# Attention decay stage: three half buffers for the decay factors, a ScalarE relu in place of a VectorE capped halving, radians in place of turns

## The chip, the cores and the metric

The kernel runs on one core of a Trainium2 chip. The metric is device time in microseconds (us) of the whole program, the median of several runs. Engines are named as in the profile: PE is TensorE, DVE is VectorE, ACT is ScalarE, POOL is GpSimd, SP is the queue that issues most transfers.

## The reference

Three layers run one after the other: a recurrent attention with complex decays, a mixture of experts with capacity, and a second one with top-1 routing. Only the first is touched.

```python
B, H, S, D = q.shape                      # 4, 8, 768, 48
mag = np.sqrt(a_re * a_re + a_im * a_im)
scale = np.minimum(mag, 0.999) / (mag + 1e-06)
a_re_n, a_im_n = (a_re * scale, a_im * scale)
for t in range(S):
    new_re = ar * S_re - ai * S_im
    new_im = ar * S_im + ai * S_re
    kv = np.einsum('bhd,bhe->bhde', k[:, :, t], v[:, :, t])
    S_re, S_im = (new_re + kv, new_im)
    y[:, :, t] = np.einsum('bhd,bhde->bhe', q[:, :, t], S_re)
```

## The kernel before, in words

The 768 positions are cut into 6 chunks (n = 0 to 5) of 128. Within a chunk the products of decays become sums of logarithms and of angles along the chunk, so that queries and keys can be scaled by cosines and sines of the summed angle times an exponential of the summed logarithm, after which plain matrix products do the rest. Every elementwise array of a chunk is 128 partitions by 1536 columns and is worked in two halves of 768 columns (g = 0, 1; `half`, `by_tile`, `in_run`).

The elementwise work of one chunk is a stream of small stages on ACT and DVE. In the order of the data: `load_decays` (L256, SP) brings the real part into `are` and the imaginary part into `aim`; `squares` (L513, ACT) squares both, `magnitude` (L390, POOL) adds them; `log_res`, `log_mags` (ACT) take logarithms; `inverses` (L540, ACT) makes the reciprocals 1/re and 1/|a|; `halves_` (L1196, DVE) writes min(0.5 log |a|^2, log 0.999) into `t2`; `corrections` (L550, ACT) makes log(1 + 1e-6/|a|) and `log_steps` (L395, POOL) subtracts it; `tangents` (DVE: `ratio_parts` L1237 and L1164) makes the argument of the arctangent; `angles` (L559, ACT) takes the arctangent (L563) and divides it by two pi with a copy (L565); `phases` (L1168, DVE) sums the turns by a scan (L1178), rounds them to the nearest integer by adding and subtracting a large number (L1181), subtracts (L1184) and carries the last column over (L1186); `waves` (L568, ACT) takes sines; `levels` (L1189, DVE) scans the logarithms (L1193); `decays` (L583, ACT) takes exponentials; `products` (L1205, DVE: L1210, L1256, L1218) makes the four scaled arrays per half. The copies `pack` (L274, SP, L282) and `pack_sines` (L402, POOL, L409) then move these by DMA into `queries` and `keys`, laid out for the matmuls, 22 DMAs a chunk on each of the two queues.

The matrix part runs in 24 steps s (chunk s // 4, batch s % 4). Per step PE makes scores (L860), outer products and rows (L872, L887, L893); DVE multiplies the scores by a triangular mask (`mask`, L1272, twice a step) and updates the state (L1292, L1297, L1305); ACT copies keys and rows out of PSUM (L611, L619, L627). The elementwise stream of chunk n+1 is interleaved by hand with the steps of chunk n: `fill(units)` on ACT and on DVE takes so many units of the stream at fixed points of each step. An engine works in program order, so a unit whose input is late holds all that stands behind it.

The loads of decays stand on the same queue as the copies. `pack(n, 1)` ends with both halves of chunk n+2, behind all 22 copies of chunk n:

```python
if g == 1 and a == 2 and n + 2 < NC:
    for one in range(2):
        load_decays(n + 2, one)
```

The two halves of `are` and `aim` are single buffers: a half may be loaded once `ratio_parts` of the chunk before has read it. The first chunk, and on ACT the squares, logarithms and reciprocals of the second, run ahead of step 0 without interleaving. Behind step 23 come the experts, which take the rest of the program (from about 262 us of the span on).

## Time and profile before

| | us |
|---|---|
| median of 3 runs | 859.66 |
| lowest and highest of the 3 | 857.15, 862.06 |
| span of the profiled execution, from its first to its last instruction | 877.7 |
| PE busy | 744.6 (85%) |
| DVE busy | 466.8 (53%) |
| ACT busy | 320.2 (36%) |
| POOL busy | 216.0 (25%) |

For the profiled execution the page gives the span only; its time outside the profiler stands nowhere by itself, and the span is 18.0 us above the median of the plain runs. Shares of busy time are means over the attention stage (about the first 262 us, where PE, DVE and ACT all work) and the expert stages (where PE is busy nearly throughout). In the first 262 us DVE is busy for 231.0 us, ACT for 205.3, PE for 187.6.

### The profile page before, as it was taken

The numbers are of one execution on the slowest core, as the hardware profiler recorded it, in microseconds if no ns is written. First come the engines' busy times: TensorE is split into PE (matmuls) and PEld (weight loads), VectorE is DVE, ScalarE is ACT, GpSimd is POOL, SyncE is SP. The second block draws the span as 40 slices with busy tenths as digits, with TensorE's granted clock in tenths as the row PEclk, the third lists the DMA queues.
The fourth block names the chain that finished last, engine by engine and source line by source line (L and its number), as shares of the span: only waits on it lengthen the run. The fifth ranks groups of instructions, "written<-read, shape, count | busy, mean of one in ns | idle before, by whom it ended". The sixth has DMA issues, their size and how long they took to land.

```text
span 877.7 us, 15041 instructions
## 1 busy us (share of the span) xinstructions
PE 744.6 (85%) x5483; PEld 554.5 (63%) x5483; DVE 466.8 (53%) x1248; ACT 320.2 (36%) x589; POOL 216.0 (25%) x280
## 2 busy tenths in 40 slices
PE   0086988899984279999999999999869999999997
PEld 0075978888883245555565655566536788877885
DVE  6979999999945746555464646463303500000000
ACT  7889898987611011111112121112111222222221
POOL 0345564745251010201111111112612210000000
PEclk9999899888986569997999999999969999999999
DMA  8294966868451313222140505063332899988991
GB/s 284 61 275 99 274 154 219 189 214 215 118 138 28 116 57 111 89 75 97 33 166 28 171 28 171 28 243 127 124 104 80 307 362 372 322 310 301 326 325 59
DMA packets 93100, 149.24 MB, mean 170 GB/s; under 512 B 21781, under 2 KB 70577, under 8 KB 92272
## 3 DMA queue, kind: packets, MB, share of 16 engines
q1 hardware_dynamic: 65584, 116.12, 39.8%
q0 software_dynamic: 11328, 23.80, 9.4%
q10 hardware_dynamic: 16128, 8.52, 3.5%
q8 instruction: 37, 0.61, 0.3%
q14 instruction: 23, 0.19, 0.1%
HBM read 112.58 MB, written 19.93 MB: 151 GB/s over the span
## 4 chain that ended last, share of the span: by engine, by line
PE 64%; DVE 12%; issue 6%; DMA 5%; SPq 5%; ACT 5%; another core or an unknown queue 1%; POOL 1%; ACTq 0%; DVEq 0%; POOLq 0%
PE bank L975 15%; PE bank L988 14%; PE bank L1093 9%; PE bank L1102 9%; PE bank L927 6%; SPq L282 5%; DMA arena<-in_a_im 3%; PE bank L860 2%; PE bank L1012 2%; DMA arena<-sorted 2%; PE bank L964 1%; DVE arena L1178 1%; DMA arena<-arena 1%; PE bank L1001 1%; DVE arena L1193 1%
## 5 line engine op out<-in xcount | busy, mean ns | idle before, releaser
L975 PE MATMUL bank<-arena 128*128 128x384 f32 x384 | 145.7, 514 | 0.0
L988 PE MATMUL bank<-arena 128*128 128x384 f32 x384 | 142.1, 505 | 0.0
L860 PE MATMUL bank<-arena 96*128 96x224 f32 (+1 forms) x384 | 89.5, 397 | 16.6 <-ACT arena L611 9.6
L1093 PEld LDWEIGHTS bank<-arena 128*128 128x128 f32 x816 | 94.1, 192 | 5.4 <-ACT arena L767 0.9
L1093 PE MATMUL bank<-arena 128*128 128x128 f32 x816 | 94.7, 275 | 0.7 <-ACT arena L767 0.7
L1102 PE MATMUL bank<-arena 128*128 128x384 f32 x272 | 93.4, 486 | 0.0
L860 PEld LDWEIGHTS bank<-arena 96*128 96x128 f32 x384 | 79.9, 228 | 21.0 <-issue 14.7
L409 POOL DMA_DIRECT2D arena<-arena x129 | 72.0, 569 | 81.9 <-DVE arena L1218 76.5
L988 PEld LDWEIGHTS bank<-arena 128*128 128x128 f32 x384 | 69.1, 193 | 34.7
L975 PEld LDWEIGHTS bank<-arena 128*128 128x128 f32 x384 | 68.6, 194 | 35.1 <-issue 3.0
L1671 DVE SCALAR_TENSOR_TENSOR arena<-bank,arena 128x384 f32<-128x384 f32 x17 | 10.5, 616 | 148.9 <-PE bank L1102 148.9
L707 ACT ACTIVATE arena<-bank 128x384 f32<-128x384 f32 x64 | 31.4, 491 | 135.1 <-PE bank L975 132.2
L475 POOL DMA_INDIRECT arena<-rows,arena x24 | 24.9, 1038 | 221.8 <-DVE arena L1456 216.6
L767 ACT ACTIVATE arena<-bank 128x128 f32<-128x128 f32 x136 | 35.8, 277 | 83.2 <-PE bank L1093 82.4
L1102 PEld LDWEIGHTS bank<-arena 128*128 128x128 f32 x272 | 49.1, 190 | 27.0
L927 PEld LDWEIGHTS bank<-arena 128*15 128x15 bf16 x1344 | 37.4, 88 | 38.6 <-DVE arena L1474 31.5
L927 PE MATMUL bank<-arena 128*15 128x8 bf16 x1344 | 43.0, 167 | 15.9 <-DVE arena L1474 15.9
L497 POOL DMA_INDIRECT out<-arena x17 | 16.7, 984 | 160.1 <-DVEq L1675 139.2
L836 PE MATMUL bank<-arena,ends_sb 128*96 128x12 f32 x20 | 3.3, 276 | 57.0 <-DMA arena<-arena 57.0
L1481 DVE TENSOR_REDUCE arena<-bank 15x1 f32<-15x8 f32 x56 | 8.6, 154 | 77.1 <-PE bank L927 77.1
L700 ACT COPY arena<-bank 128x384 f32<-128x384 f32 x24 | 11.5, 479 | 99.4 <-PE bank L964 89.3
L1218 DVE TENSOR_TENSOR arena<-arena 128x768 f32<-128x768 f32 x48 | 43.8, 954 | 0.8
(266 smaller groups left out, 1160.9 us busy)
## 6 DMA issues: line engine op xcount, KB each, us to landing
arena<-in_moe_w SPq DMA_DIRECT2D x50, 1536.0 KB, 7.7
arena<-arena POOLq DMA_DIRECT2D x47, 144.0 KB, 3.6
arena<-arena SPq DMA_DIRECT2D x46, 144.0 KB, 3.7
arena<-in_v SPq DMA_DIRECT2D x6, 1024.0 KB, 10.0
arena<-in_a_re SPq DMA_DIRECT2D x12, 384.0 KB, 4.3
arena<-in_a_im SPq DMA_DIRECT2D x12, 384.0 KB, 4.9
arena<-in_q SPq DMA_DIRECT2D x12, 384.0 KB, 6.6
arena<-in_k SPq DMA_DIRECT2D x12, 384.0 KB, 7.4
```

Of the source, the lines that this page charges most:

```text
L282: sp.dma_start(dst, src).then_inc(ev(f"packed{g}"), 16)
L409: pool.dma_start(dst, src).then_inc(ev(f"sines_packed{g}"), 16)
L475: pool.indirect_dma_start(out=xe[p][:, t * DM:(t + 1) * DM], out_offset=None, in_=rows1, in_offset=bass.IndirectOffsetOnAxis(ap=toks_i[:, ...
L707: act.activation(hT[n % 2][:, f * CAP:(f + 1) * CAP], pP[f % 2][:, 0:CAP], ACT.Relu)\
L767: act.activation(hT[p][:, f * P:(f + 1) * P], slot_hidden[f % 4][:, 0:P], ACT.Relu).then_inc(ev("relu2"), 1)
L860: mm = pe.matmul(bank[i][:, to:to + width], keys[p][0:SD, j * KW + e * P:j * KW + (e + 1) * P], queries[p][0:SD, from_:from_ + width], sta ...
L927: mm = pe.matmul(search_bank[0:TH, counts_at:counts_at + E], cmp_[:, n * TH:(n + 1) * TH], co[:, n * E:(n + 1) * E], start=(n == 0), stop= ...
L975: mm = pe.matmul(pP[f % 2][:, 0:CAP], w1_sb[p][:, kt * FF + f * P:kt * FF + (f + 1) * P], xeT[p][:, kt * CAP:(kt + 1) * CAP], start=(kt == ...
L988: mm = pe.matmul((pY, pKV)[m % 2][:, 0:DM], hT[p][:, f * CAP + t * P:f * CAP + (t + 1) * P], w2_sb[p][:, f * DM:(f + 1) * DM], start=(f == ...
L1093: mm = pe.matmul(slot_hidden[f % 4][:, 0:P], w1_sb[p][:, kt * FF + f * P:kt * FF + (f + 1) * P], xeT[p][:, kt * P:(kt + 1) * P], start=(kt ...
L1102: mm = pe.matmul((pY, pKV)[p][:, 0:DM], hT[p][:, f * P:(f + 1) * P], w2_sb[p][:, f * DM:(f + 1) * DM], start=(f == 0), stop=(f == FT - 1))
L1218: dve.tensor_tensor(by_tile(dst, g), by_tile(src, g), in_run(cs, g) if wave is cs else by_tile(sn, g), ALU.mult)\
```

## The change

1. The two halves of `are` and `aim` become a ring of three half buffers (`spare` is the third; the old array `t1` goes). Half g of chunk n uses place (2n + g) mod 3. Half 0 of chunk n+3 is loaded behind q, k and v of chunk n+1, which is ahead of the copies of chunk n+1; half 1 of chunk n+2 stays at the end of the copies of chunk n. The arrival semaphores are split by parity of the chunk.
2. `halves_` on DVE goes. ACT makes relu(log 0.999 - 0.5 log |a|^2), in `inverses`, ahead of each exponential, and `log_steps` adds; `levels` subtracts in its scan, so the sign is turned there. The logarithm in `corrections` now works in place in `mg` and takes 1/0.999 as a bias.
3. The copy of ACT that divided the angle by two pi goes; the scan sums radians. The rounding writes an int32 array (`turns`, the storage of `sn`) by a multiplication, and the reduction multiplies and subtracts in one instruction that reads int32. The carry is a multiplication.
4. The squared imaginary part goes to `en` (for chunk 1 to `keys[1]`); ACT therefore waits for copies in `squares` and for `mag2` in `decays`.
5. Table sets are named by hand: one set with both exponential and logarithm serves `inverses` and `corrections`, so the load between them goes (5 loads a chunk become 4).
6. The units of DVE's stream drop from 24 to 22 a chunk, and the two units ahead of step 0 go.

```diff
@@ -90,6 +90,8 @@
         ident = sb("ident", [P, P], F32)
         ucum = sb("ucum", [P, P], F32)
         half_pi = sb("half_pi", [P, 1], F32)
+        cap_log = sb("cap_log", [P, 1], F32)
+        cap_inverse = sb("cap_inverse", [P, 1], F32)
...
         RUN = P + 2
-        are, aim, qn, kn, t1, mg, ep, en, sn = (at(W) for _ in range(9))
+        are, aim, spare, qn, kn, mg, ep, en, sn = (at(W) for _ in range(9))
...
         at_end = at(TILES)
         gate = at(HALF // P * RUN, BF16)
+        turns = sn.bitcast(I32)
...
+        def re_of(n, g):
+            return (half(are, 0), half(are, 1), half(spare, 0))[(2 * n + g) % 3]
+
+        def im_of(n, g):
+            return (half(aim, 0), half(aim, 1), half(spare, 1))[(2 * n + g) % 3]
+
+        def tiles_of(piece):
+            return piece.rearrange("p (j t) -> p j t", t=P)
...
+        def im_squared(n):
+            return keys[1] if n == 1 else en
...
             def load_decays(n, g):
                 cols = slice(g * HALF, (g + 1) * HALF)
-                if n >= 1:
-                    sp.wait_ge(ev("ratio_parts"), 2 * (2 * (n - 1) + g + 1))
-                sp.dma_start(half(are, g), a_re[n, :, cols]).then_inc(ev(f"decays_in{g}"), 16)
-                sp.dma_start(half(aim, g), a_im[n, :, cols]).then_inc(ev(f"decays_in{g}"), 16)
+                arrived = ev(f"decays_in{n % 2}{g}")
+                if 2 * n + g >= 3:
+                    sp.wait_ge(ev("ratio_parts"), 2 * (2 * n + g - 2))
+                sp.dma_start(re_of(n, g), a_re[n, :, cols]).then_inc(arrived, 16)
+                sp.dma_start(im_of(n, g), a_im[n, :, cols]).then_inc(arrived, 16)
...
                     if g == 1 and a == 2 and n + 2 < NC:
-                        for one in range(2):
-                            load_decays(n + 2, one)
+                        load_decays(n + 2, 1)
...
+            load_decays(2, 0)
             for n in range(NC):
                 for g in range(2):
                     pack(n, g)
@@ -304,6 +320,8 @@
                     for g in range(2):
                         load_qk(n + 1, g)
                     load_v(n + 1)
+                if n + 3 < NC:
+                    load_decays(n + 3, 0)
...
+            link(pool.memset(cap_log[:, :], LN_CAP))
+            link(pool.memset(cap_inverse[:, :], 1.0 / 0.999))
...
                 pool.wait_ge(ev("squared"), 2 * (2 * (n - 1) + g + 1))
                 pool.wait_ge(ev("carried"), 2 * (n - 1) + g + 1)
-                pool.tensor_tensor(half(mg, g), half(mg, g), half(t1, g), ALU.add).then_inc(ev("mag2"), 1)
+                pool.tensor_tensor(half(mg, g), half(mg, g), half(im_squared(n), g), ALU.add).then_inc(ev("mag2"), 1)
...
                 pool.wait_ge(ev("tangent"), 2 * n + 2)
-                pool.wait_ge(ev("halved"), 2 * n + g + 1)
+                pool.wait_ge(ev("shortfall"), 2 * n + g + 1)
                 pool.wait_ge(ev("corrections"), 2 * n + g + 1)
-                pool.tensor_tensor(in_run(t2, g), in_run(t2, g), by_tile(t1, g), ALU.subtract).then_inc(ev("log_steps"), 1)
...
 
                 for g in range(2):
-                    act.wait_ge(ev(f"decays_in{g}"), 32 * (n + 1))
-                    act.wait_ge(ev("halved"), 2 * (n - 1) + g + 1)
+                    act.wait_ge(ev(f"decays_in{n % 2}{g}"), 32 * (n // 2 + 1))
                     act.wait_ge(ev("log_steps"), 2 * (n - 1) + g + 1)
-                    act.activation(half(mg, g), half(are, g), ACT.Square).then_inc(ev("squared"), 1)
-                    act.activation(half(t1, g), half(aim, g), ACT.Square).then_inc(ev("squared"), 1)
+                    if n >= 2:
+                        act.wait_ge(ev(f"packed{g}"), PACKS * (n - 1))
+                    act.activation(half(mg, g), re_of(n, g), ACT.Square).then_inc(ev("squared"), 1)
+                    act.activation(half(im_squared(n), g), im_of(n, g), ACT.Square).then_inc(ev("squared"), 1)
                     yield
...
             def log_res(n):
 
+                act.preload_act_table_set("natural_log")
                 for g in range(2):
-                    act.wait_ge(ev(f"decays_in{g}"), 32 * (n + 1))
...
             def inverses(n):
 
+                act.preload_act_table_set("natural_log_exp_and_others")
                 for g in range(2):
                     act.wait_ge(ev("log_re"), 2 * n + g + 1)
                     act.activation(in_run(t3, g), in_run(t3, g), ACT.Exp, scale=-1.0).then_inc(ev("recips"), 1)
                     yield
                 for g in range(2):
                     act.wait_ge(ev("log_mag"), 2 * n + g + 1)
-                    act.activation(half(t1, g), half(mg, g), ACT.Exp, scale=-0.5).then_inc(ev("inverted"), 1)
+                    if n == 0:
+                        act.wait_ge(ev("runs_cleared"), 2)
+                    act.activation(in_run(t2, g), by_tile(mg, g), ACT.Relu, scale=-0.5, bias=cap_log[:, 0:1])\
+                       .then_inc(ev("shortfall"), 1)
+                    act.activation(half(mg, g), half(mg, g), ACT.Exp, scale=-0.5).then_inc(ev("inverted"), 1)
                     yield
 
             def corrections(n):
 
                 for g in range(2):
                     act.wait_ge(ev("inverted"), 2 * n + g + 1)
-                    act.activation(half(t1, g), half(t1, g), ACT.Ln, scale=1e-6, bias=1.0).then_inc(ev("corrections"), 1)
+                    act.activation(half(mg, g), half(mg, g), ACT.Ln, scale=1e-6 / 0.999, bias=cap_inverse[:, 0:1]).then_inc(ev("corrections"), 1)
...
                 for g in range(2):
                     act.wait_ge(ev("tangent"), 2 * n + g + 1)
                     act.activation(in_run(cs, g), in_run(cs, g), ACT.Arctan, scale=-1.0).then_inc(ev("angles"), 1)
-                    act.wait_ge(ev("angles"), 2 * n + g + 1)
-                    act.activation(in_run(cs, g), in_run(cs, g), ACT.Copy, scale=1.0 / TWO_PI).then_inc(ev("in_turns"), 1)
...
             def decays(n):
 
...
                         act.wait_ge(ev(f"packed{g}"), PACKS * n)
                     act.activation(by_tile(ep, g), in_run(t2, g), ACT.Exp).then_inc(ev("decayed"), 1)
                     yield
+                    if 1 <= n < NC - 1:
+                        act.wait_ge(ev("mag2"), 2 * (n + 1) + g + 1)
                     act.activation(by_tile(en, g), in_run(t2, g), ACT.Exp, scale=-1.0).then_inc(ev("decayed"), 1)
...
                 for g in range(2):
                     u = 2 * n + g
-                    dve.wait_ge(ev("in_turns"), u + 1)
+                    dve.wait_ge(ev("angles"), u + 1)
...
                     dve.tensor_tensor_scan(all_runs(t3, g), gate, all_runs(cs, g), 0.0, ALU.mult, ALU.add)                       .then_inc(ev("scanned"), 1)
                     dve.wait_ge(ev("scanned"), u + 1)
                     yield
-                    dve.tensor_scalar(by_tile(sn, g), in_run(t3, g), MAGIC, MAGIC, ALU.add, ALU.subtract).then_inc(ev("rounded"), 1)
+                    dve.tensor_scalar(by_tile(turns, g), in_run(t3, g), 1.0 / TWO_PI, None, ALU.mult).then_inc(ev("rounded"), 1)
                     dve.wait_ge(ev("rounded"), u + 1)
                     yield
-                    dve.tensor_tensor(in_run(t3, g), in_run(t3, g), by_tile(sn, g), ALU.subtract).then_inc(ev("reduced"), 1)
+                    dve.scalar_tensor_tensor(in_run(t3, g), in_run(t3, g), 1.0 / TWO_PI, by_tile(turns, g), ALU.mult, ALU.subtract)\
+                       .then_inc(ev("reduced"), 1)
                     dve.wait_ge(ev("reduced"), u + 1)
-                    dve.tensor_copy(by_run(cs, g)[:, :, 1], by_run(t3, g)[:, :, RUN - 1]).then_inc(ev("carried"), 1)
+                    dve.tensor_scalar(by_run(cs, g)[:, :, 1], by_run(t3, g)[:, :, RUN - 1], TWO_PI, None, ALU.mult).then_inc(ev("carried"), 1)
                     yield
 
             def levels(n):
 
                 for g in range(2):
                     dve.wait_ge(ev("log_steps"), 2 * n + g + 1)
-                    dve.tensor_tensor_scan(all_runs(t2, g), gate, all_runs(t2, g), 0.0, ALU.mult, ALU.add).then_inc(ev("levels"), 1)
-                    yield
-
-            def halves_(n):
-
-                for g in range(2):
-                    dve.wait_ge(ev("log_mag"), 2 * n + g + 1)
-                    if n >= 1:
-                        dve.wait_ge(ev("decayed"), 2 * (2 * (n - 1) + g + 1))
-                    dve.tensor_scalar(in_run(t2, g), by_tile(mg, g), 0.5, LN_CAP, ALU.mult, ALU.min).then_inc(ev("halved"), 1)
+                    dve.tensor_tensor_scan(all_runs(t2, g), gate, all_runs(t2, g), 0.0, ALU.mult, ALU.subtract).then_inc(ev("levels"), 1)
...
-                    dve.wait_ge(ev("halved"), g + 1)
+                    dve.wait_ge(ev("shortfall"), g + 1)
                     dve.wait_ge(ev("corrections"), g + 1)
-                    dve.tensor_tensor(in_run(t2, g), in_run(t2, g), by_tile(t1, g), ALU.subtract).then_inc(ev("log_steps"), 1)
+                    dve.tensor_tensor(in_run(t2, g), in_run(t2, g), by_tile(mg, g), ALU.add).then_inc(ev("log_steps"), 1)
...
                 yield from products(n)
-                if n + 1 < NC:
-                    yield from halves_(n + 1)
...
             set_units(1)
-            for stage in (tangents(0), halves_(0)):
-                for _ in stage:
-                    pass
+            for _ in tangents(0):
+                pass
...
             def all_waves():
-                yield from halves_(1)
                 for n in range(1, NC):
                     yield from chunk_waves(n)
...
             for s in range(STEPS):
-                first, second, third = ((4, 0, 4), (0, 4, 2), (0, 2, 2), (0, 4, 2))[s % B]
-                if s == 0:
-                    fill(2)
+                first, second, third = ((4, 0, 4), (0, 4, 2), (0, 2, 2), (0, 4, 0))[s % B]
                 if s < STEPS - B:
```

Three places in the order of the instructions. First the SP queue, behind the copies of chunk 0 (names: `in_a_re` and `in_a_im` are the decays, `in_q`, `in_k`, `in_v` the inputs, `arena<-arena` a copy). Before, from the last two copies on:

```order
L282 DMA arena<-arena 48x6x128
L282 DMA arena<-arena 16x2x128
L260 DMA arena<-in_a_re 128x768 [waits ratio_parts]
L261 DMA arena<-in_a_im 128x768
L260 DMA arena<-in_a_re 128x768 [waits ratio_parts]
L261 DMA arena<-in_a_im 128x768
L267 DMA arena<-in_q 128x768 [waits sines_packed0]
L268 DMA arena<-in_k 128x768
L267 DMA arena<-in_q 128x768 [waits sines_packed1]
L268 DMA arena<-in_k 128x768
L273 DMA arena<-in_v 128x2048
L282 DMA arena<-arena 32x2x128 [waits products]
```

And in the change:

```order
L298 DMA arena<-arena 48x6x128
L298 DMA arena<-arena 16x2x128
L276 DMA arena<-in_a_re 128x768 [waits ratio_parts]
L277 DMA arena<-in_a_im 128x768
L283 DMA arena<-in_q 128x768 [waits sines_packed0]
L284 DMA arena<-in_k 128x768
L283 DMA arena<-in_q 128x768 [waits sines_packed1]
L284 DMA arena<-in_k 128x768
L289 DMA arena<-in_v 128x2048
L276 DMA arena<-in_a_re 128x768 [waits ratio_parts]
L277 DMA arena<-in_a_im 128x768
L298 DMA arena<-arena 32x2x128 [waits products]
```

One half of the decays stands where two stood, and another half now stands behind v and ahead of the next copies.

Second ACT, chunk 3's reciprocals up to the arctangents, between two copies out of PSUM. Before:

```order
L543 ACT_TABLE_LOAD
L543 ACTIVATE arena<-arena 128x6x128 [waits log_re] x2
L619 COPY arena<-bank 128x512 [waits x_ready,rows_ready]
L627 COPY x_rows<-bank 128x416 [waits rows_stored1,logits_taken,x_ready]
L547 ACTIVATE arena<-arena 128x768 [waits log_mag] x2
L554 ACT_TABLE_LOAD
L554 ACTIVATE arena<-arena 128x768 [waits inverted] x2
L556 ACT_TABLE_LOAD
L634 DMA rows<-x_rows 512x1x96 [waits x_taken]
```

And in the change:

```order
L563 ACT_TABLE_LOAD
L566 ACTIVATE arena<-arena 128x6x128 [waits log_re] x2
L647 COPY arena<-bank 128x512 [waits x_ready,rows_ready]
L655 COPY x_rows<-bank 128x416 [waits rows_stored1,logits_taken,x_ready]
L572 ACTIVATE arena<-arena,cap_log 128x6x128 [waits log_mag]
L574 ACTIVATE arena<-arena 128x768
L572 ACTIVATE arena<-arena,cap_log 128x6x128 [waits log_mag]
L574 ACTIVATE arena<-arena 128x768
L581 ACTIVATE arena<-arena,cap_inverse 128x768 [waits inverted] x2
L583 ACT_TABLE_LOAD
```

The table load between the exponentials and the logarithms is gone, two activations with `cap_log` have come between.

Third DVE, from the last products of chunk 1 to the masks of step 4. Before:

```order
L1218 TENSOR_TENSOR arena<-arena 128x768 [waits scaled] x2
L1202 TENSOR_SCALAR arena<-arena 128x6x128 [waits decayed,log_mag] x2
L1312 TENSOR_REDUCE lg<-x_rows 128x8 [waits x_taken]
L1240 TENSOR_TENSOR arena<-arena 128x768 [waits recips]
L1241 TENSOR_TENSOR arena<-arena 128x6x128
L1164 SCALAR_TENSOR_TENSOR arena<-arena 128x6x128 [waits ratio_parts]
L1240 TENSOR_TENSOR arena<-arena 128x768 [waits recips]
L1241 TENSOR_TENSOR arena<-arena 128x6x128
L1164 SCALAR_TENSOR_TENSOR arena<-arena 128x6x128 [waits ratio_parts]
L1279 COPY arena<-bank 96x32 [waits scores]
L1272 TENSOR_TENSOR arena<-bank,ucum 128x512 [waits rows_ready,scores] x2
```

And in the change:

```order
L1238 TENSOR_TENSOR arena<-arena 128x768 [waits scaled] x2
L1330 TENSOR_REDUCE lg<-x_rows 128x8 [waits x_taken]
L1260 TENSOR_TENSOR arena<-arena 128x768 [waits recips]
L1261 TENSOR_TENSOR arena<-arena 128x6x128
L1192 SCALAR_TENSOR_TENSOR arena<-arena 128x6x128 [waits ratio_parts]
L1260 TENSOR_TENSOR arena<-arena 128x768 [waits recips]
L1261 TENSOR_TENSOR arena<-arena 128x6x128
L1192 SCALAR_TENSOR_TENSOR arena<-arena 128x6x128 [waits ratio_parts]
L1297 COPY arena<-bank 96x32 [waits scores]
L1290 TENSOR_TENSOR arena<-bank,ucum 128x512 [waits rows_ready,scores] x2
```

The pair of L1202 is gone; the factors of the next chunk and the masks follow the products directly.

## Rows read from the trace of the kernel before

**Rows 1.** The chain that ended last, by line (page, part 4)

```profile
PE bank L975 15%; PE bank L988 14%; PE bank L1093 9%; PE bank L1102 9%; PE bank L927 6%; SPq L282 5%; DMA arena<-in_a_im 3%; PE bank L860 2%; PE bank L1012 2%; DMA arena<-sorted 2%; PE bank L964 1%; DVE arena L1178 1%; DMA arena<-arena 1%; PE bank L1001 1%; DVE arena L1193 1%
```

**Rows 2.** Windows: stretch, length, busy of PE, PEld, DVE, ACT, POOL, clock, DMA

```profile
73.25:111.15 37.90, 33.47 (x265) 31.12 (x263) 36.27 (x51) 33.83 (x47) 22.89 (x26) 0.86 0.77 216
111.15:150.79 39.64, 34.55 (x300) 32.30 (x300) 38.58 (x54) 34.83 (x50) 22.62 (x26) 0.91 0.71 206
150.79:190.29 39.50, 34.36 (x300) 32.37 (x300) 37.23 (x54) 35.12 (x50) 22.63 (x26) 0.91 0.73 207
190.29:230.15 39.86, 35.72 (x300) 33.88 (x300) 38.44 (x53) 33.29 (x48) 15.48 (x24) 0.87 0.63 166
```

**Rows 3.** Waits, 73.25 to 230.15 us: total us, times, longest

```profile
ACT arena L519 <- DMA arena<-in_a_im: 8.4, 6, 2.0
...
DVE arena L1272 <- PE bank L860: 2.1, 2, 1.4
DVE arena L1210 <- ACT arena L588: 0.9, 2, 0.5
```

**Rows 4.** Timeline of the SP queue: start, us, line, transfer, count

```profile
152.81 13.98 SPq L282 DMA_DIRECT2D arena<-arena  x15
...
172.18 0.59 SPq L260 DMA_DIRECT2D arena<-in_a_re  x1
```

**Rows 5.** Timeline of DVE: start, us, line, operation, idle before

```profile
131.75 1.27 DVE L1272 TENSOR_TENSOR arena<-bank,ucum 128x512 f32<-128x512 f32 x2
...
133.53 2.02 DVE L1305 TENSOR_TENSOR arena<-arena 96x384 f32<-96x384 f32 x1
...
164.62 1.20 DVE L1202 TENSOR_SCALAR arena<-arena 128x768 f32<-128x768 f32 x2
...
173.47 0.69 DVE L1272 TENSOR_TENSOR arena<-bank,ucum 128x512 f32<-128x512 f32 x1 [1.38 <-PE bank L860]
...
211.90 1.27 DVE L1272 TENSOR_TENSOR arena<-bank,ucum 128x512 f32<-128x512 f32 x2
```

**Rows 6.** Timeline of PE at the first scores of three chunks

```profile
126.64 4.88 PE L860 MATMUL bank<-arena 96*128 96x224 f32 x16
...
165.94 0.82 PE L836 MATMUL bank<-arena,ends_sb 128*96 128x12 f32 x4 [2.91 <-DMA arena<-arena]
...
167.88 5.55 PE L860 MATMUL bank<-arena 96*128 96x224 f32 x16
...
207.94 3.27 PE L860 MATMUL bank<-arena 96*128 96x224 f32 x16
```

**Rows 7.** Windows over two of these scores (columns as in rows 2)

```profile
165.90:173.50 7.60, 7.56 (x31) 7.13 (x32) 6.15 (x10) 6.74 (x9) 4.32 (x7) 0.57 0.80 189
206.90:211.20 4.30, 4.30 (x32) 4.30 (x31) 4.23 (x6) 4.23 (x6) 1.79 (x4) 1.00 0.88 226
```

**Rows 8.** Groups by shape on DVE: busy us, mean ns, idle before

```profile
L1184 DVE TENSOR_TENSOR arena<-arena 128x768 f32<-128x768 f32 x12 | 11.5, 959 | 0.4
...
L1181 DVE TENSOR_SCALAR arena<-arena 128x768 f32<-128x768 f32 x12 | 6.7, 560 | 0.4
...
L1443 DVE TENSOR_TENSOR arena<-arena,lane 128x768 bf16<-128x768 int32 x28 | 26.9, 960 | 1.0
```

**Rows 9.** Groups by shape on ACT, first 262 us

```profile
L565 ACT ACTIVATE arena<-arena 128x768 f32<-128x768 f32 x12 | 10.1, 844 | 0.4
...
L554 ACT ACT_TABLE_LOAD x6 | 7.7, 1283 | 0.1
```

**Rows 10.** Timelines ahead of step 0, of ACT and of DVE

```profile
20.03 0.84 ACT L565 ACTIVATE arena<-arena 128x768 f32<-128x768 f32 x1
...
20.93 1.78 DVE L1178 TENSOR_TENSOR_SCAN arena<-arena 128x780 f32<-128x780 bf16 x1
```

**Rows 11.** Timelines of POOL and ACT at the second sum of squares

```profile
184.24 5.33 POOL L393 TENSOR_TENSOR arena<-arena 128x768 f32<-128x768 f32 x1 [3.58 <-DVE arena L1186]
...
192.17 0.84 ACT L590 ACTIVATE arena<-arena 128x768 f32<-128x768 f32 x1
```

23 lines of the change are left out of this document (13 added, 10 removed).

## The prediction

> **What bounds the kernel now.** I read the chain that ended last, then windows, then the waits of single engines, then timelines. The chain says how much of the program the change can touch: its large shares are matmul lines of the experts; of the lines touched it names the SP queue's copies (L282, 5%) and the landing of `a_im` (3%) [rows 1]. Eight per cent of 877.7 us is 70 us, and read alone it would say that the loads behind the copies pace the attention. The windows say otherwise. They run from the first product of one chunk (L1256) to that of the next: 37.9, 39.6, 39.5 and 39.9 us, and DVE is busy for 36.3, 38.6, 37.2 and 38.4 of them, ACT for some 34, PE for some 35 [rows 2]. A chunk is bounded by DVE as far as DVE never waits.
>
> Two engines do wait. ACT waits for `a_im` 8.4 us in six waits, at most 2.0 each [rows 3]. But of ACT's lateness only 0.9 us reaches DVE, in two waits at the products. DVE's other wait is 2.1 us for PE's scores at the first masks of a chunk, 1.4 us of it in one place [rows 3]. There the mask at 173.47 stood for scores that began at 167.88, and PE itself had stood 2.91 us for the copies (165.94) [rows 5, 6]. That is a second ring: products, copies, scores, masks, scans, products. It is about as long as DVE's work, so what is taken from DVE's work while the copies travel pays only until the mask meets the scores.
>
> **The change part by part.** The sum is made against the profiled execution (span 877.7). Its attention stage, 262 us, is taken to shorten by as many us in plain runs, so I subtract from their median of 859.66; the 18.0 us between the two stay as they are.
>
> *The pair of L1202.* From its start at 164.62 to the next row of DVE are 1.13 us, in each of five chunk streams, while the copies travel [rows 5]; in the stage ahead of step 0, about as much again, twice. What of it counts depends on the mask that follows. Chunk by chunk:
> - Stretch 73 to 111: the mask already waits (2.1 in all less the 1.38 at 173.47 leaves some 0.7 here) [rows 3, 5]: 0.
> - 111 to 151: the scores end at 126.64 + 4.88 = 131.52; the second mask of the pair at 131.75 starts 0.62 later than the first, at about 132.37 [rows 5, 6]. Slack 0.85, so 0.85 of the 1.13 counts.
> - 151 to 190: the mask waits 1.38: 0.
> - 190 to 230: the scores end at 207.94 + 3.27 = 211.21, the second mask starts at about 212.52, slack 1.3 [rows 5, 6]: 1.13 counts.
> - Sum 1.98.
>
> *Contention behind it.* In the stretch from 111 the state update at 133.53 took 2.02 us with 384 elements, where a two-operand instruction of 768 takes 0.96 [rows 5, 8]; POOL adds log steps at that moment. POOL's add comes 1.13 earlier and the update 0.85 earlier, so some 0.27 less of it overlaps: 0.27.
>
> *The two copies of ACT for two relus.* Each copy takes 0.844 [rows 9], a relu over the same shape is taken as the same. Busy time stays; the place changes. Ahead of step 0 the copy at 20.03 stands right before the scan at 20.93, with nothing to cover it [rows 10]. The relus go where the table load of 1.28 goes away [rows 9]: two of at most 0.844, against 1.283, so `corrections` starts between 0 and 0.4 us later than it did. The scan is then held by the arctangent of half 0 or by the last log step on DVE, which without L1202 ends one instruction earlier. Bounds of the gain: 0.84, the copy, and 0.44, the copy less those 0.4. I take the upper one, since activations in a row overlap a little, so that two cost less than twice 0.844 and the load's 1.283 has its own gap on top. The two small memsets more on POOL end before the first decays land. The pair of L1202 ahead of the second chunk lies in front of a mask that waits for scores: 0 more.
>
> *The load ahead, and one table load less.* Half 0 of the squares finds its data landed; half 1 is issued first behind the copies (172.18) instead of third [rows 4]. ACT gets back up to 2.0 us of wait and 1.28 us of table load per chunk. What of it is on the path is DVE's wait for ACT: 0.9 in all [rows 3]. The rest ends as ACT waiting for masks. Term 0.9.
>
> *int32 and radians.* The rounding (L1181) is one of 768 elements at 0.560, the plain two-operand rate is 0.959 [rows 8]. No row has an instruction of this width that writes int32; bounds: 0.56 (same instruction, another type of the same size) and 0.96 (one element at a time). I take 0.56, the row with the same line, shape and byte counts. VectorE reads int32 of 768 columns in 0.960, as fast as f32 [rows 8], so the reduction, now two operations in one instruction, stays at 0.96. The carry covers six columns: 0. The Trainium skill, in "VectorE: DVE Perf Modes", section "What auto-detection actually checks", makes the double rate for one source depend on where tensors lie and on their outermost dimension, not on int32 or f32; by that rule the int32 write stays at 0.56, and without it the rival below would weigh more.
>
> *New waits.* (a) `squares` of half g waits for copies of the chunk before last; for half 1 these are the copies that its own load stood behind already: 0. (b) `decays` waits for POOL's second sum, which started at 184.24 and took 5.33, until 189.57; the exponential that now waits started at 192.17, and ACT's earlier arrival still meets the masks of that step first [rows 11]. Bounds 0 and 1 us of ACT time, which nothing on DVE needs: 0. (c) The load of half 0 of chunk n+3 waits on the SP queue for factors that DVE makes before the first masks; behind it stand only copies that start 15 us and more later [rows 4]: 0. From the end of the copies on the queue is shorter by two transfers and longer by two behind v: 0.
>
> Sum: 1.98 + 0.27 + 0.85 + 0.9 = 4.0 us. **859.7 - 4.0 = 855.7 us.**
>
> **The rivals.**
> (A) *The copies land earlier too.* If they do, DVE's 2.1 us for scores go, and the pairs of L1202 in the stretches with 0 count: 2 x 1.13, and the 0.28 left in the second: 4.6 more, 851.1 us. For it: chain and ACT's waits both name this queue [rows 1, 3], and 15 copies took 13.98 us, 0.93 each [rows 4], so there is room. Against: no load shared the queues with the copies before either.
> (B) *A slower PE at the scores.* The 16 matmuls of first scores took 5.55 us at a granted clock of 0.57 and 3.27 at 1.00 [rows 6, 7]: mostly the level of 1.2 GHz there, 2.4 here. The slow ones came behind a PE that had stood for the copies. Let the one full-clock case fall as well: the scores end 2.28 later, past the mask by 1.0 plus 0.4 for the matmuls ahead of them, so that stretch loses 1.4 instead of gaining 1.13: 858.2 us.
> (C) *The int32 write drops to one element at a time.* 12 instructions of 0.96 instead of 0.56, all behind the masks and on DVE's path: +4.8, 860.5 us, slower than before. It decides from 0.56 + 4.0/12 = 0.89 us on.
> (D) *ScalarE was the wrong engine.* If ACT paces, each relu costs its 0.84 against the 0.60 of the old instruction on DVE (1.20 for two [rows 5]): 12 x 0.24 = 2.9, and no gain is left: 862.6 us. Against: ACT stands idle some 4.5 us of a 39.5 us stretch [rows 2] and loses a table load. The Trainium skill, "ScalarE: Activation LUTs", section "Rules for kernel authors", says to do relu on VectorE; by that rule this edit is a loss, and the trace disagrees since DVE is the fuller engine.
> (E) *The ring does not do what it says.* Only one half is loaded ahead; the other still ends behind 22 copies. If ACT's wait merely moves to half 1, the 0.9 goes: 856.6 us, inside the forecast's own range.
>
> **How the numbers follow.** Chances: the forecast with E 0.52, A 0.22, B 0.12, C 0.09, D 0.03, anything else slower 0.02. The forecast's own range is 853.5 to 857.7. The range reaches down just below A and up to about B and most of C: 850.5 to 860.3; it leaves out the far side of A, D and the end of C. What a measurement of this kernel can tell from no change is about 0.5%, 4.3 us: faster means below 855.4. The forecast lies 0.3 above that line, so of its 0.52 I count 0.22 as faster, with A 0.44. Slower means above 864.0: of D and the rest 0.04, and 0.02 for C together with B, in all 0.06. Same is what is left, 0.50.
>
> **What would show each step.** In the changed profile: the group of L1209 at 0.56 (C at 0.96); ACT's wait for `a_im` close to zero, or all of it at half 1 (E); DVE's wait for ACT at L1230 gone; DVE's wait for PE's scores larger than 2.1 us, about 4 to 5 us, since DVE comes to the masks earlier (A if it is below 2); the scan of chunk 0 at about 20.1 instead of 20.93; the stretch from product to product shorter by 0, 1.7, 0.4 and 1.1 us; the granted clock at the fourth first scores still 1.00 (B below 0.8). The forecast is wrong if the stretches shorten by over 2 us each, or if one grows.

## The result, and the profile after

The changed kernel takes 847.94 us (six runs, 846.92 to 849.76) against 858.5 of the kernel before beside it (six runs): ratio 0.9892, 95% interval 0.9864 to 0.992, so 1.1% faster. In two later groups of runs it took 848.97 (ratio 0.9912, 0.988 to 0.9944) and 849.97 (0.9932, 0.9912 to 0.9952). The gain is 6 to 10.6 us where 4.0 was forecast, and the time lies below the range given (850.5 to 860.3).

The windows of the four stretches after, from first product to first product, with the columns of [rows 2]:

```profile
71.79:109.41 37.62, 33.93 (x267) 31.68 (x265) 34.98 (x49) 32.58 (x46) 22.59 (x26) 0.85 0.75 217
109.41:147.32 37.91, 34.31 (x300) 32.32 (x300) 36.13 (x51) 34.85 (x51) 22.60 (x26) 0.91 0.75 216
147.32:185.23 37.91, 34.28 (x300) 32.31 (x300) 36.82 (x51) 34.28 (x49) 22.59 (x26) 0.91 0.69 195
185.23:222.99 37.76, 34.27 (x300) 32.38 (x300) 36.37 (x51) 31.07 (x45) 15.44 (x24) 0.91 0.65 175
```

They are shorter by 0.28, 1.73, 1.59 and 2.10 us, where 0, 1.7, 0.4 and 1.1 were forecast, and now nearly equal. The attention stage ends 7.7 us earlier in this pair of profiles (262.98 for 270.64). The span fell by more, 877.7 to 847.2, but the rest is in the experts, which the change leaves alone: they took 607.1 us in the first profile of before, and 585 to 588 in each of the first four profiles of the experiments below. So the first profile was off by some 20 us there; the sum was rightly made on the attention stage alone.

Waits after, from 71 to 223 us (compare [rows 3]):

```profile
DVE arena L1290 <- PE bank L888: 4.5, 4, 1.8
...
ACT arena L639 <- DVE arena L1290: 10.2, 7, 4.4
...
ACT arena L540 <- DMA arena<-in_a_im: 1.6, 2, 1.2
```

ACT's wait for `a_im` fell from 8.4 to 1.6, its wait for DVE's masks rose from 5.3 to 10.2, and DVE's wait for ACT is gone. Gone too is a third wait of DVE in the kernel before, which [rows 3] does not list: the state update waited for PE in the fourth stretch.

```profile
198.53 0.55 DVE L1297 TENSOR_TENSOR arena<-bank,arena 96x384 f32<-96x384 f32 x1 [0.91 <-PE bank L872]
```

DVE waits *longer* for scores than before, 4.5 for 2.1 (about 4 to 5 was forecast), and yet each stretch is shorter. The DVE timeline behind the first masks of the second stretch shows why (start, us, line, operation, idle before):

```profile
128.91 0.68 DVE L1290 TENSOR_TENSOR arena<-bank,ucum 128x512 f32<-128x512 f32 x1
130.85 0.69 DVE L1290 TENSOR_TENSOR arena<-bank,ucum 128x512 f32<-128x512 f32 x1 [1.27 <-PE bank L888]
131.46 0.54 DVE L1315 TENSOR_TENSOR arena<-bank,arena 96x384 f32<-96x384 f32 x1
132.04 0.66 DVE L1323 TENSOR_TENSOR arena<-arena 96x384 f32<-96x384 f32 x1
132.63 1.77 DVE L1206 TENSOR_TENSOR_SCAN arena<-arena 128x780 f32<-128x780 bf16 x1
```

and POOL beside it, after and then before (the same columns):

```profile
128.97 3.31 POOL L420 TENSOR_TENSOR arena<-arena 128x768 f32<-128x768 f32 x2 [2.19 <-DVE arena L1192]
136.33 1.83 POOL L413 TENSOR_TENSOR arena<-arena 128x768 f32<-128x768 f32 x1 [4.05 <-DVE arena L1215]
```

```profile
131.82 3.31 POOL L400 TENSOR_TENSOR arena<-arena 128x768 f32<-128x768 f32 x2 [3.28 <-DVE arena L1164]
```

The scan of the kernel before at the same place (DVE):

```profile
135.48 1.77 DVE L1178 TENSOR_TENSOR_SCAN arena<-arena 128x780 f32<-128x780 bf16 x1
```

Before, the update started at 133.53 and took 2.02 [rows 5]: POOL's two adds ran from 131.82 to 135.13, and the scan came at 135.48, 24.33 us behind the first product. After, the adds start where DVE's tangents end, 1.1 us sooner counted from the first product; they end at 132.28, the update soon behind them, and the scan starts at 132.63, 23.22 behind the first product. The mask waited 1.27 us for scores in between and nothing was lost: with no wait the update would have stood behind POOL instead (after_busy12, below, shows this).

The four gains divide as follows. In the second and third stretch the scan comes 1.11 us earlier, in the fourth 2.10: 1.1 of the add and 1.0 of the wait at 198.53. DVE's two waits for ACT, 0.5 and 0.4 us, stood at the ends of the second and the third, and the rest is 0.1 each. In the first stretch no update stands behind these masks; the scan comes at 22.9 us in both profiles, in the changed kernel behind a wait of 1.77 for scores, and little is gained. In the third stretch of the kernel before, scores and add ended together: behind the mask that waited, the update took its 0.56, and the scan came at 24.34 all the same. There the add alone could not have given 1.11. The first scores ended sooner too, 20.7 us behind the first product instead of 22.6.

Smaller steps, by groups of instructions (busy us, mean ns, idle before):

```profile
L1212 DVE SCALAR_TENSOR_TENSOR arena<-arena 128x768 f32<-128x768 f32 x12 | 11.5, 958 | 0.4
L1209 DVE TENSOR_SCALAR arena<-arena 128x768 int32<-128x768 f32 x12 | 6.7, 560 | 0.4
L572 ACT ACTIVATE arena<-arena,cap_log 128x768 f32<-128x768 f32 x12 | 11.2, 932 | 0.0
```

The int32 write stays at 0.560 [rows 8]. The relu takes 0.93, not the copy's 0.84. Ahead of step 0 (ACT, then DVE, as in [rows 10]; the second block is of the kernel before):

```profile
19.41 1.58 ACT L590 ACTIVATE arena<-arena 128x768 f32<-128x768 f32 x2
...
20.28 1.78 DVE L1206 TENSOR_TENSOR_SCAN arena<-arena 128x780 f32<-128x780 bf16 x1 [0.37 <-ACT arena L590]
```

```profile
18.25 1.02 DVE L1202 TENSOR_SCALAR arena<-arena 128x768 f32<-128x768 f32 x2
19.19 1.82 DVE L1248 TENSOR_TENSOR arena<-arena 128x768 f32<-128x768 f32 x2
```

The scan comes 0.65 earlier, between the 0.44 and 0.84 given, but not for the reason given. In the kernel before it stood behind DVE's own pair and log steps as much as behind ACT's copy: it shows no idle time before it. The pair gave 0.94 on DVE, the two relus and the missing copy decide that ACT is now 0.37 late. Last, windows over the first scores of the second stretch, the second scores right behind, and the first scores of the fourth stretch (columns as in [rows 2]):

```profile
124.54:130.81 6.27, 6.27 (x19) 5.69 (x20) 4.97 (x7) 5.28 (x7) 4.08 (x7) 0.51 0.88 212
131.53:134.74 3.21, 3.21 (x21) 3.18 (x19) 3.14 (x5) 2.49 (x5) 0.76 (x1) 1.00 0.98 302
200.30:206.24 5.94, 5.94 (x19) 5.43 (x20) 5.04 (x7) 4.66 (x6) 3.75 (x6) 0.54 0.83 205
```

The first scores are now on the level of 1.2 GHz (granted 0.51 and 0.54), behind a PE that stood for the copies (8.5 us in four waits, at most 3.1), in the fourth stretch too; the second ones follow 0.7 us behind at the level of 2.4 GHz.

### The profile page after: what moved, and what is told of

The parts are those of the page before. It is cut to its first block, busy times and chain, and to the rows that moved or that the text cites. A ratio compares the mean times of both kernels' runs of the same rounds, so it can differ in the third digit from the quotient of the medians.

```text
span 847.2 us, 15017 instructions
## 1 busy us (share of the span) xinstructions
PE 737.7 (87%) x5483; PEld 551.2 (65%) x5483; DVE 458.8 (54%) x1236; ACT 313.5 (37%) x583; POOL 215.5 (25%) x282
## 4 chain that ended last, share of the span: by engine, by line
PE 68%; DVE 15%; DMA 6%; SPq 5%; issue 4%; ACT 2%; POOL 1%; POOLq 0%; DVEq 0%; ACTq 0%
PE bank L1003 16%; PE bank L1016 14%; PE bank L1121 9%; PE bank L1130 9%; PE bank L888 6%; SPq L298 5%; PE bank L955 4%; DMA arena<-arena 2%; DVE arena L1206 2%; DMA arena<-sorted 2%; DVE arena L1222 2%; PE bank L1040 2%; PE bank L992 1%; DVE arena L1212 1%; PE bank L1029 1%
## 5 line engine op out<-in xcount | busy, mean ns | idle before, releaser
L1003 PE MATMUL bank<-arena 128*128 128x384 f32 x384 | 143.8, 509 | 0.0
L1016 PE MATMUL bank<-arena 128*128 128x384 f32 x384 | 139.8, 499 | 0.0
L888 PE MATMUL bank<-arena 96*128 96x224 f32 (+1 forms) x384 | 92.5, 407 | 11.5 <-ACT arena L639 5.2
L1130 PE MATMUL bank<-arena 128*128 128x384 f32 x272 | 93.4, 486 | 0.0
L888 PEld LDWEIGHTS bank<-arena 96*128 96x128 f32 x384 | 82.6, 235 | 15.8 <-issue 9.6
L1016 PEld LDWEIGHTS bank<-arena 128*128 128x128 f32 x384 | 68.4, 191 | 34.7
L735 ACT ACTIVATE arena<-bank 128x384 f32<-128x384 f32 x64 | 31.4, 491 | 130.3 <-PE bank L1003 130.3
L955 PEld LDWEIGHTS bank<-arena 128*15 128x15 bf16 x1344 | 37.4, 88 | 36.5 <-DVE arena L1488 32.5
L517 POOL DMA_INDIRECT out<-arena x17 | 16.7, 982 | 161.0 <-DVEq L1689 140.3
```

What stands on the lines that cost most here:

```text
L735: act.activation(hT[n % 2][:, f * CAP:(f + 1) * CAP], pP[f % 2][:, 0:CAP], ACT.Relu)\
L888: mm = pe.matmul(bank[i][:, to:to + width], keys[p][0:SD, j * KW + e * P:j * KW + (e + 1) * P], queries[p][0:SD, from_:from_ + width], sta ...
L955: mm = pe.matmul(search_bank[0:TH, counts_at:counts_at + E], cmp_[:, n * TH:(n + 1) * TH], co[:, n * E:(n + 1) * E], start=(n == 0), stop= ...
L1003: mm = pe.matmul(pP[f % 2][:, 0:CAP], w1_sb[p][:, kt * FF + f * P:kt * FF + (f + 1) * P], xeT[p][:, kt * CAP:(kt + 1) * CAP], start=(kt == ...
L1016: mm = pe.matmul((pY, pKV)[m % 2][:, 0:DM], hT[p][:, f * CAP + t * P:f * CAP + (t + 1) * P], w2_sb[p][:, f * DM:(f + 1) * DM], start=(f == ...
L1130: mm = pe.matmul((pY, pKV)[p][:, 0:DM], hT[p][:, f * P:(f + 1) * P], w2_sb[p][:, f * DM:(f + 1) * DM], start=(f == 0), stop=(f == FT - 1))
```

## The experiments

All runs, the median of each beside its ratio to the kernel before in the same group. Medians of different groups are compared below; the kernel before itself had medians of 855.9 to 858.5 in its groups, so a difference between groups is sure only to some 2 us. "Stretches" are the four from the second first product on, from one profiled execution; "scan" is the start of the first scan behind the first masks, in us behind the first product of the second and third of them.

| kernel | us | ratio, 95% | stretches | scan |
|---|---|---|---|---|
| before, profile of the front | 859.66 | | 37.90, 39.64, 39.50, 39.86 | 24.33, 24.34 |
| after, profile above | 847.94 | 0.9892, 0.9864 to 0.992 | 37.6, 37.9, 37.9, 37.8 | 23.22, 23.23 |
| before_again | 859.35 | 1.0008, 0.9978 to 1.0039 | 42.6, 39.8, 42.1, 38.9 | 24.33, 24.33 |
| before_relu | 864.56 | 1.0073, 1.0039 to 1.0107 | 41.3, 42.4, 39.5, 38.2 | 23.23, 23.72 |
| before_radians | 855.93 | 0.9992, 0.9963 to 1.0021 | 39.8, 40.0, 41.5, 38.9 | 24.33, 24.42 |
| after_loads_back | 855.24 | 0.9971, 0.9947 to 0.9995 | 39.1, 40.3, 39.5, 37.9 | 23.32, 24.74 |
| after_again | 848.97 | 0.9912, 0.988 to 0.9944 | 37.1, 37.9, 37.9, 37.8 | 23.22, 23.22 |
| after_third | 849.97 | 0.9932, 0.9912 to 0.9952 | 37.0, 39.2, 38.7, 37.8 | 23.79, 24.04 |
| after_pair_back | 853.47 | 0.9955, 0.9932 to 0.9977 | 38.3, 39.2, 39.2, 39.0 | 24.47, 24.47 |
| after_table_back | 850.84 | 0.9937, 0.9913 to 0.996 | 37.0, 38.1, 37.9, 37.8 | 23.44, 23.23 |
| after_busy1 | 848.45 | 0.9904, 0.9867 to 0.9941 | 37.5, 38.9, 38.1, 37.7 | 24.19, 23.37 |
| after_busy12 | 851.92 | 0.9945, 0.9918 to 0.9972 | 38.1, 38.1, 38.0, 37.8 | 23.22, 23.32 |
| after_short_add | 847.99 | 0.9902, 0.9868 to 0.9936 | 37.3, 37.4, 38.4, 36.5 | 21.96, 21.96 |
| after_busy12_short_add | 848.93 | 0.991, 0.9878 to 0.9942 | 36.9, 38.3, 37.0, 36.5 | 23.06, 21.97 |
| loads_back_keys_first | 859.93 | 1.0025, 1.0001 to 1.0048 | 38.7, 41.3, 42.7, 37.8 | 24.58, 26.25 |
| loads_back_short_mag | 855.23 | 0.9972, 0.9945 to 1.0 | 40.3, 40.1, 41.1, 37.8 | 23.23, 26.56 |
| after_act_late | 854.85 | 0.9948, 0.9916 to 0.9981 | 38.5, 38.2, 38.4, 37.8 | 23.23, 23.23 |
| after_pool_late | 851.83 | 0.9926, 0.9896 to 0.9957 | 39.2, 37.8, 40.4, 36.3 | 21.76, 24.38 |
| after_pool_split | 850.06 | 0.9909, 0.9876 to 0.9941 | 38.4, 38.0, 38.0, 37.7 | 22.45, 22.46 |
| after_two_tables | 847.33 | 0.9897, 0.9877 to 0.9916 | 38.7, 39.9, 39.7, 37.8 | 23.24, 25.01 |

after_again and after_third are the changed kernel once more, expected at 846 to 850 us; both times came. Of after_again it was also expected that every first group of scores takes 5.9 to 6.3 us; they took 5.8, 6.1, 5.8 and 3.3.

**The parts.** The kernel before once more, unchanged:

> The kernel before, unchanged, profiled once more. First theory (the trace of before is typical): the memset that opens the expert stages (L1391) starts at 270.6 us within 1, the five stretches from product to product are 40.1, 37.9, 39.6, 39.5 and 39.9 within 0.5, and the last copy of half 0 lands 14 to 15 us behind the first product. Rival (the 2 us by which the copies land sooner in the changed kernel are chance): here too they land 13.2 to 13.7 us behind it in most chunks, and the opening is 1 to 3 us earlier. The expert stages (opening to end) took 607.1 us in that trace and 584.2 in the changed kernel's; if that is a trait of the one execution, they take 585 to 598 here.

The first theory fell: the expert stages open at 275.2 us, and the stretches are 42.6, 39.8, 42.1 and 38.9. The experts took 588 us.

The relu part alone (relu on ScalarE, the table load in front of the corrections kept), its main lines:

```diff
-    dve.tensor_scalar(in_run(t2, g), by_tile(mg, g), 0.5, LN_CAP, ALU.mult, ALU.min)
...
+    act.activation(in_run(t2, g), by_tile(mg, g), ACT.Relu, scale=-0.5, bias=cap_log[:, 0:1])
...
```

> The kernel before with part 2 alone: the pair of L1202 gone from DVE, relu on ACT, the ACT table load kept between the exponentials and the logarithms. DVE theory: the stretches shorten by 0 to 1.9 us as in the changed kernel, in all 4 to 5 us of its 7.7. Rival (ACT and its loads pace): ACT gets 1.7 us of work more per chunk with nothing taken off, waits for a_im stay at 8 us or more, and the stage ends within 1 us of before or later.

Radians and int32 turns alone:

```diff
-    act.activation(in_run(cs, g), in_run(cs, g), ACT.Copy, scale=1.0 / TWO_PI)
...
-    dve.tensor_scalar(by_tile(sn, g), in_run(t3, g), MAGIC, MAGIC, ALU.add, ALU.subtract)
+    dve.tensor_scalar(by_tile(turns, g), in_run(t3, g), 1.0 / TWO_PI, None, ALU.mult)
...
```

> The kernel before with part 3 alone: the ACT copy of the angles gone, radians, int32 rounding. DVE theory: DVE's work is the same, so only the 0.85 us ahead of step 0 and at most 0.9 us of waits for ACT come: the opening of the expert stages 1 to 2 us earlier. Rival (ACT paces): 1.7 us less ACT work per chunk shortens each stretch by 1 us or more, 5 us in all. The int32 rounding takes 0.56 us.

The changed kernel with both halves loaded behind the copies:

```diff
-                        load_decays(n + 2, 1)
+                        for one in range(2):
+                            load_decays(n + 2, one)
...
-            load_decays(2, 0)
...
-                if n + 3 < NC:
-                    load_decays(n + 3, 0)
```

> The changed kernel with both halves of the decays loaded behind the copies again, as before (the ring's storage stays). DVE theory: ACT waits for a_im about 6 to 9 us again, DVE hardly notices, the opening of the expert stages stays within 0.7 us of the changed kernel's 263.0. Rival (the load ahead is what pays, or what lets the copies land sooner): the opening is 2 us or more later, and the last copy of half 0 lands 14 to 15 us behind the first product again.

Without the load ahead 5.3 to 7.3 us of the gain are gone, by the three medians of the changed kernel. Radians alone do nothing that can be measured; ahead of step 0 too they move nothing, the scan being at 21.08 us, directly behind DVE's own work. Relu alone is *slower*, although its scan in the second stretch comes 1.1 us earlier. About 1.8 us of this stand ahead of step 0: from ScalarE's second table load (11.28 us) to the first product of chunk 0 are 24.4 us instead of 22.55. For the rest the trace offers a candidate and no proof: ScalarE comes to the keys copies of the first step at 22.5 to 23.4 us behind the first product instead of 22.25 to 22.8 in before_again, and TensorE's next scores wait for these, but the four stretches together are no longer than in before_again (161.4 for 163.4). The Trainium skill, "ScalarE: Activation LUTs", section "Rules for kernel authors", would have relu on VectorE; for this part alone the time agrees. The whole change with this work back on VectorE and off ScalarE was not run.

The profile of before_again shows what a long stretch is made of, 42.1 us here. Windows over the first scores, the gap behind, the second scores and the work behind these:

```profile
169.65:174.61 4.96, 4.96 (x20) 4.61 (x20) 4.93 (x7) 4.46 (x5) 2.80 (x6) 0.66 0.94 217
174.61:177.90 3.29, 0.87 (x8) 0.70 (x8) 3.22 (x7) 2.25 (x5) 2.15 (x2) 0.93 0.74 133
177.93:184.24 6.31, 6.31 (x18) 5.68 (x19) 5.63 (x7) 3.21 (x6) 2.26 (x2) 0.50 0.96 332
184.40:187.80 3.40, 3.40 (x26) 3.28 (x27) 1.58 (x3) 1.87 (x5) 0.52 (x1) 0.50 1.06 412
```

and its timelines of PE and DVE:

```profile
177.92 6.32 PE L860 MATMUL bank<-arena 96*128 96x224 f32 x16 [2.45 <-ACT arena L611]
```

```profile
184.28 0.69 DVE L1272 TENSOR_TENSOR arena<-bank,ucum 128x512 f32<-128x512 f32 x1 [0.61 <-PE bank L860]
186.78 0.55 DVE L1297 TENSOR_TENSOR arena<-bank,arena 96x384 f32<-96x384 f32 x1 [1.81 <-PE bank L872]
```

PE stood 2.45 us for ScalarE's keys copy, and the second scores then ran at a granted clock of 0.50, the level of 1.2 GHz: 6.31 us for 3.21. DVE pays 2.4 us, and its wait names PE alone. ScalarE's lateness is in there, one engine removed.

**The pair.** Two idle instructions put where VectorE's pair stood:

```diff
                 yield from products(n)
+                if n + 1 < NC:
+                    for g in range(2):
+                        dve.tensor_scalar(by_tile(sn, g), by_tile(sn, g), 1.0, 0.0, ALU.mult, ALU.add)
...
```

> The changed kernel with two instructions of 0.56 us (half of sn over itself) put where VectorE's pair of L1202 stood, in each of the four stretches. Theory 1 (the scan behind the first masks starts when GpSimd's second log-step add ends, and this add starts behind VectorE's tangents): tangents, both adds and the scan 1.1 us later in every stretch, whether the mask waits or not: scan 24.3 us behind the first product instead of 23.2, 852.5 to 854.5 us. Theory 2 (the record's: the pair counts only where the mask does not wait for scores): 849 to 851, the waits of VectorE for scores smaller by what is added.

DVE and POOL in its second stretch:

```profile
133.01 2.02 DVE L1327 TENSOR_TENSOR arena<-arena 96x384 f32<-96x384 f32 x1
134.96 1.77 DVE L1206 TENSOR_TENSOR_SCAN arena<-arena 128x780 f32<-128x780 bf16 x1
```

```profile
131.30 3.31 POOL L420 TENSOR_TENSOR arena<-arena 128x768 f32<-128x768 f32 x2 [3.33 <-DVE arena L1192]
```

The scan is back at 24.47 and the stretches at 39.2, 39.2 and 39.0: 1.2 us more in each of these three, as wide as the pair is here, and the first is 0.7 to 1.2 longer. That is 4.4 to 4.9 us in the four stretches; the median is 4.5 above that of after_again (3.5 and 5.5 above the other two; the interval of the ratio overlaps a little with that of after_again). In the changed kernel the masks of these three stretches waited 1.27, 0.57 and 0.87 us for scores, here they wait for none. By the prediction's rule (the pair counts only where the mask does not wait) 1.2 us more would have cost 0, 0.6 and 0.3; they cost 1.2 each time, and the rule falls.

**The add that holds the update.** POOL's second add cut to 128 of 768 columns; the other columns of that half keep their level without the correction:

```diff
-  pool.tensor_tensor(in_run(t2, g), in_run(t2, g), by_tile(mg, g), ALU.add)
+  tiles = slice(0, 1) if g == 1 else slice(0, TILES // 2)
+  pool.tensor_tensor(in_run(t2, g)[:, tiles, :], in_run(t2, g)[:, tiles, :], by_tile(mg, g)[:, tiles, :], ALU.add)
...
```

> The changed kernel with GpSimd's second log-step add cut to 128 of 768 columns (the other columns of that half keep their level without the correction). Theory 1 (the state update is held by this add): the update behind the first masks takes 0.55 us instead of 1.1 to 2.0, the scan starts at 22.8 instead of 23.2 where the mask waited for scores to 21.0 and at 21.9 where it did not: 1 to 3 us less in all, 845 to 848. Theory 2 (the update is long for another reason): update 1.1 and more, 848 to 850.

DVE, then POOL:

```profile
131.00 0.75 DVE L1325 TENSOR_TENSOR arena<-arena 96x384 f32<-96x384 f32 x1
131.68 1.77 DVE L1208 TENSOR_TENSOR_SCAN arena<-arena 128x780 f32<-128x780 bf16 x1
```

```profile
129.29 2.04 POOL L421 TENSOR_TENSOR arena<-arena 128x768 f32<-128x768 f32 x2 [2.19 <-DVE arena L1194]
```

The update takes 0.75 and the scan starts at 21.96, so the hold is this add. The cleanest stretch is 36.49 for 37.75; the whole time is not measurably less than the changed kernel's. In the profile the third stretch, 38.35 long, had its second scores at 6.31 again. The Trainium skill, "SBUF — State Buffer", section "SBUF: two separate sides", says that GpSimd and VectorE (in a two-port mode, or with two SBUF inputs against a GpSimd instruction that reads SBUF) take one port pair as an exclusive lock: the one that starts first has it for its whole instruction, and the other stands. The traces agree: the update of after_pair_back at 133.01 started some 0.1 us behind the second of the two adds that end at 134.61 and took 2.02 instead of 0.55, to 0.4 us behind that end, and the masks, with one input in PSUM, took at most 0.69 each in all profiles.

**The clock.** Idle matmuls in TensorE's stands (`keep_busy`, whose definition is left out here, issues so many matmuls into a bank about to be overwritten; the profile counts each twice, as 96x224), 4 ahead of the first scores, or these and 5 ahead of the second:

```diff
+                if c < NC - 1 and s >= 1 and b == 0:
+                    pe.wait_ge(ev("masked"), 2 * (s - 1) + 1)
+                    pe.wait_ge(ev("keys_turned"), 2 * (s - 1) + 1)
+                    keep_busy(bank[0], 4)
+                if c < NC - 1 and s >= 1 and b == 1:
+                    keep_busy(bank[5 + (s - 1) % 2], 5)
                 pe.wait_ge(ev(f"packed{b // 2}"), packs_by(c, b // 2))
```

> The changed kernel with 4 idle matmuls (results overwritten) in front of a chunk's first scores, where TensorE stands about 2 us for the copies. Theory 1 (TensorE's stand brings the 1.2 GHz level onto the scores behind it, and a second stand brings it again): first scores 3.3 us instead of 5.9 to 6.3, VectorE's 4.5 us of waits there gone, but TensorE then stands 2 us and more for the keys copies and the second scores take 5 to 6.3 us instead of 3.2; stretches 38 to 41 us, 850 to 860 us in all. Theory 2 (the low level comes from elsewhere): first scores stay at 6 us, 848 to 850. Theory 3 (a stand costs only itself): both groups at 3.3, 843 to 845.

> As the kernel with 4 idle matmuls ahead of the first scores, and 5 more ahead of the second scores, where TensorE stands for the keys copies. Theory 1 (a stand brings the low level onto the scores behind it): both groups at 3.3 us, VectorE no longer waits for scores in these two steps, stretches 36.7 to 37.5 us, 843 to 846 us. Theory 2 (the low level comes from elsewhere): 849 to 853, the added matmuls only delay.

With both, the first scores took 3.27 us and the second 3.19 to 3.27 in all four stretches (5.9 to 6.3 and 3.21 in the changed kernel), so filling the stands took the low level away. DVE waited for no scores in these two steps. The time did not follow (851.92, no better than the changed kernel). In the second stretch of after_busy12:

```profile
130.39 1.27 DVE L1300 TENSOR_TENSOR arena<-bank,ucum 128x512 f32<-128x512 f32 x2
131.59 0.54 DVE L1325 TENSOR_TENSOR arena<-bank,arena 96x384 f32<-96x384 f32 x1
132.16 2.02 DVE L1333 TENSOR_TENSOR arena<-arena 96x384 f32<-96x384 f32 x1
134.11 1.77 DVE L1216 TENSOR_TENSOR_SCAN arena<-arena 128x780 f32<-128x780 bf16 x1
```

The masks start at once, the update stands behind POOL, and the scan is at 23.22 as ever. The first theory's time, 843 to 846, did not come. With the 4 matmuls alone no clear pattern came, and the time was as before, 848.45: first scores 4.96, 3.27, 6.32 and 3.27, and second scores of 4.95 once. Both cures together:

> The kernel with idle matmuls ahead of the first and second scores (851.9 us; no mask of VectorE waits there) and GpSimd's second add cut to 128 columns. Theory 1 (the waits for scores and the add on GpSimd stand side by side, and the later of the two counts): now both are gone, scan at 21.9 instead of 23.2, stretches 36.8 instead of 38.1, 846 to 848 us. Theory 2 (VectorE is bound by something else in between, as ScalarE's waves): scan early, the products late, stretches still 38, 850 to 853.

3.0 us less than after_busy12, with stretches of 36.5 to 37.0 in three of four, as theory 1 has it; the one of 38.3 began its first scores only at 16.4, for the copies. The time, 848.93, is above theory 1's 846 to 848 and no better than the changed kernel's.

**The load ahead.** Squares behind the keys copies of the second step, with the loads back:

```diff
-  first, second, third, fourth = ((2, 0, 0, 0), (2, 3, 5, 0), (0, 2, 2, 2), (0, 2, 4, 0))[s % B]
+  first, second, third, fourth = ((2, 0, 0, 0), (0, 5, 5, 0), (0, 2, 2, 2), (0, 2, 4, 0))[s % B]
```

> The changed kernel with both halves loaded behind the copies again (855.2 us in that form), and with ScalarE's squares behind its two keys copies of a chunk's second step instead of ahead of them. Theory 1 (the wait for a_im costs because it stands in front of the keys copies, and TensorE's third scores wait for these): third scores start 29.5 us behind the first product again instead of 30.7 to 32, and most of the 7 us comes back: 849 to 851 us. Theory 2 (the squares themselves, and with them the waves and decays, are late): 854 to 857 us, the third scores early but ScalarE and VectorE late behind them. Theory 3 (the transfers collide with something in this place): no change from 855.

Theory 1 fell: 4.7 us slower than with the squares in front (after_loads_back). The third scores came earlier in one stretch only (27.8 us behind the first product), and the time was lost behind them, the squares ending at 30.5 to 34.6 us instead of 30.2 to 31.4. What the loads behind the copies do is plain in the profile of after_loads_back, in its second stretch. ACT, DVE, POOL:

```profile
137.50 0.84 ACT L538 ACTIVATE arena<-arena 128x768 f32<-128x768 f32 x1 [5.02 <-DMA arena<-in_a_im]
...
140.06 0.84 ACT L538 ACTIVATE arena<-arena 128x768 f32<-128x768 f32 x1 [0.98 <-DMA arena<-in_a_im]
...
141.55 0.84 ACT L637 COPY arena<-bank 128x384 f32<-128x384 f32 x2
```

```profile
138.77 1.77 DVE L1204 TENSOR_TENSOR_SCAN arena<-arena 128x780 f32<-128x780 bf16 x1
140.57 1.99 DVE L1207 TENSOR_SCALAR arena<-arena 128x768 int32<-128x768 f32 x1
```

```profile
139.16 2.98 POOL L411 TENSOR_TENSOR arena<-arena 128x768 f32<-128x768 f32 x1 [5.98 <-ACT arena L539]
```

ACT's first square stands 5.02 us for `a_im`, the keys copies come straight behind the squares (31.4 us behind the first product, 27.5 in the changed kernel), and POOL's add of the squares now meets DVE's rounding, which takes 1.99 for 0.56. In the changed kernel that add (136.33, above) is over, at 138.16, before the rounding at 139.84. Two kernels ask which of this pays. The first has three idle squares on ScalarE ahead of the real ones of half 0, all transfers as in the changed kernel. The second has the first magnitude add cut to 128 columns (the square of `a_im` left out of the rest of that half) and the loads back:

```diff
+                        for k in range(3 if g == 0 else 0):
+                            act.activation(half(mg, g), re_of(n, g), ACT.Square).then_inc(ev("idle_work"), 1)
...
```

```diff
+                cols = slice(0, P) if g == 0 else slice(0, HALF)
+                pool.tensor_tensor(half(mg, g)[:, cols], half(mg, g)[:, cols], half(im_squared(n), g)[:, cols], ALU.add)
```

> The changed kernel, all transfers as they are, with three idle squares (2.3 to 2.5 us) on ScalarE in front of the squares of half 0, in three of the four stretches. Theory 1 (the load ahead pays because ScalarE's squares come earlier, so that GpSimd's magnitude add behind them no longer runs beside VectorE's rounding, and the keys copies no longer stand behind the squares): the magnitude add moves from 26.9 to 28 or 29 us behind the first product, the rounding behind the second scan takes 1.99 instead of 0.56, the third scores start 1 to 2 us later: stretches 39 to 40 us, 851 to 855 us. Theory 2 (the transfers of the two halves were in the way of the copies, ScalarE has slack): 848 to 850.

> The changed kernel with both halves loaded behind the copies (855.2 us in that form) and GpSimd's first magnitude add of a chunk cut to 128 of 768 columns (the square of a_im is left out of the other columns of that half). Theory 1 (this add meets VectorE's rounding): the rounding never takes 1.99, stretches 0.7 to 1.4 shorter where it did, 851 to 853.5. Theory 2 (only the keys copies behind the squares count): 854 to 856.

ScalarE's lateness alone costs 5.9 us by the medians (854.85 against 848.97) and 3.1 by the ratios, whose intervals overlap; its twelve runs lie between 848.2 and 858.7. So it costs about as much as the loads back, or half of it. The profile does not show how: its stretches are 38.5, 38.2, 38.4 and 37.8, not the 39 to 40 of theory 1, and it has the rounding at length once only:

```profile
102.34 1.99 DVE L1212 TENSOR_SCALAR arena<-arena 128x768 int32<-128x768 f32 x1
```

```profile
100.82 3.09 POOL L413 TENSOR_TENSOR arena<-arena 128x768 f32<-128x768 f32 x1 [5.67 <-ACT arena L544]
```

but taking the collision away gave nothing back (855.23): no rounding was long, and three stretches still took 40.1 to 41.1, with third scores of 4.95 and 6.06 us behind late keys copies in two and late first scores (18.7) in the third. So the collision is one way of several, and not the one that holds when the others are there.

**The table load.**

```diff
             def corrections(n):
+                act.preload_act_table_set("natural_log")
```

> The changed kernel with the table load of 1.28 us in front of the corrections put back. It lands in ScalarE's row ahead of the arctangents: corrections 1.28 us later, the second arctangent, which waits for VectorE at 19.5 us behind the first product, some 0 to 0.3 us later, the keys copies as much. Theory 1 (ScalarE has slack there): 848 to 850 us. Theory 2 (ScalarE's lateness reaches TensorE's second scores, which wait for the keys copies): over 0.5 us in each stretch and the low clock on the second scores in some, 851 to 855.

1.9 us more, which the intervals do not tell from none; its stretches are those of the changed kernel, and the first product of chunk 0 is at 34.7 instead of 32.7 (after_again). Of these 2.0 us 0.6 stood there already before the load, since the decays landed later; the load's share is 1.4. The opposite, two more loads away (no load in `log_res` and in `inverses`, the first of all from the other set):

> A version that may beat the changed kernel: the logarithms of log_res and log_mags also from the set of natural_log_exp_and_others, so that ScalarE loads two tables a chunk instead of four (2.56 us less of its time a chunk, and as much ahead of step 0). Where VectorE or its share with GpSimd sets the pace (stretches 37.75 to 37.9), nothing changes there; ahead of step 0 the loads lie on the path: 1 to 3 us less, 845 to 847.5. If ScalarE still reaches the others through the keys copies: down to 843. If nothing waits for ScalarE any more: 847 to 849.

> The changed kernel once more, beside the version with two table loads: 846 to 850 us.

847.33 against 849.97 beside it, the first product of chunk 0 at 30.9 against 32.9. So a table load counts ahead of step 0. The intervals overlap a little (0.9877 to 0.9916, 0.9912 to 0.9952), and 847.33 is hardly below the 847.94 of the changed kernel's first runs. It is the lowest median of all, and may be the better kernel; these runs do not show it.

**Moving the add.** POOL's second log-step add, or its second half, behind the carry, beside masks that read PSUM, with ScalarE's squares of half 1 behind the keys copies:

```diff
+                if g == 1:
+                    pool.wait_ge(ev("carried"), 2 * n + 1)
...
-                first, second, third, fourth = ((2, 0, 0, 0), (2, 3, 5, 0), (0, 2, 2, 2), (0, 2, 4, 0))[s % B]
+                first, second, third, fourth = ((2, 0, 0, 0), (1, 4, 5, 0), (0, 2, 2, 2), (0, 2, 4, 0))[s % B]
```

> A version that may beat the changed kernel: GpSimd's second log-step add waits for VectorE's carry behind the first scan, so that it runs beside VectorE's masks of the second step (these read PSUM), and ScalarE's squares of half 1 move behind the keys copies. If the state update is free at once: scan at 21.9 to 22.8 instead of 23.2 us, stretches 36.7 to 37.5, 844 to 847.5. If the later squares and the later magnitude adds cost more on VectorE (rounding of 1.99 again, decays late): 849 to 855.

> As the version with the second log-step add moved, but only its second half of 384 columns waits for the carry; the first stays where it was. Scan at 22.2 to 22.8, stretches 37 to 37.7, 845 to 848 if the later squares cost nothing; 849 to 855 if they do.

The scan comes at 21.76 in two stretches of after_pool_late, one of which took 36.3, and at 22.45 in two of after_pool_split; but the magnitude add moves back too and meets the rounding in three stretches of the first (2.0 us for 0.56) or the second scan in two of the other (2.76 for 1.77). Nothing is won.

## Why the prediction was wrong

- **The pair of L1202, 1.98.** Wrong. The step "151 to 190: the mask waits 1.38: 0", and with it the slack of 0.85 in the stretch before, took the mask's meeting with the scores for the thing that ends last. In the changed kernel that is POOL's second add, which starts behind DVE's tangents and holds the update: a mask may wait up to about 1.3 us and nothing is lost. In the second stretch the scores ended 1.0 us later than before (21.4 for 20.4 us behind the first product), the mask waited 1.27, and the scan still came 1.11 earlier. Putting a pair back cost 4.5 us (after_pair_back). The row for it stood in the argument (the update of 2.02) and was read as a small loss by contention. That the second stretch was forecast to 0.1 us (0.85 and 0.27 for the 1.11) is luck. The third stretch has a second cause: there the scores themselves came 1.9 us sooner, where the prediction held them fixed. The first stretch's 0 came near in this pair of profiles (0.28), but with the pair back it too was 0.7 to 1.2 longer.
- **Contention, 0.27.** Wrong in kind. The hold is a release time, not an overlap to be summed. It also hides some 1.3 us of lateness of TensorE in each stretch (scan at 23.22 with the add, 21.96 without), so that "DVE's wait for scores" and rival B's slower clock, which did come (0.54), cost next to nothing.
- **The load ahead and a table load, 0.9.** Wrong by most: 5.3 to 7.3 us were lost with the loads back. "Of ACT's lateness only 0.9 us reaches DVE" read DVE's direct waits for ACT. These 0.9 are gone in the changed kernel as forecast, but ACT reached DVE through TensorE too: in the kernel before by the wait of 0.91 at 198.53, which the sum left out, and in before_again by keys copies and the clock (2.4 us in one stretch). With the loads back it also came through POOL (the magnitude add beside the rounding, 1.4). The profile that the sum was made on was a mild one: before_again has two stretches of 42. What relu alone cost, part of which lies ahead of step 0, has to be set against these gains; they do not simply add up.
- **Ahead of step 0, 0.85.** 0.65 in the profile, inside its bounds, by another path. "With nothing to cover it" was wrong: DVE's own pair and log steps ended as late as the copy, and with the copies gone and the pair kept (before_radians) the scan stayed at 21.08. It needed both to go. That the missing table load has to pay for the relus there was right: put back, it cost 1.4 us.
- **int32 at 0.56, the new waits at 0.** Right, by the traces: DVE has no new wait. Right also was that DVE would wait 4 to 5 us for scores. Rival D fell in the whole kernel; before_relu alone came out slower.
- **Rival A** was nearest in time and wrong in mechanism: DVE's waits for scores rose to 4.5 where it wanted under 2. Its condition is not settled. First scores, which wait for the copies, start 15.0, 15.1, 14.4 and 15.1 us behind the first product instead of 15.5, 15.5, 17.1 and 17.7, but before_again has 14.9, 15.2, 14.6 and 17.0, and after_third 14.7 to 16.9. The stretches shortened by 0.28 to 2.10; the sign given for a wrong forecast (over 2 us each) was met in one.

Open: how the load ahead's gain divides between the keys copies, the clock and the magnitude add, and why the scores of the third stretch came sooner. Open too: the first scores starting 16.7 to 18.9 us behind the first product in some stretches with the loads back, and at 16.9 once in after_third and 19.2 once in after_busy1; no run isolates the copies.

## What to carry to other kernels

A wait that names one engine may cost nothing, because another hold that shows no wait at all ends later: look for instructions that take longer than their group's shortest, and see what ran on GpSimd beside them. When one engine's lateness is costed, follow it through every engine that waits for it, not only the one that sets the end. And profile the kernel before more than once before a path is summed to a tenth.

## What the runs showed of the hardware

- An update of 384 columns on VectorE beside a GpSimd add took 2.02 us instead of 0.55 (after_pair_back); a rounding with one input, at twice the columns per us of a two-input instruction, 1.99 instead of 0.56 (after_loads_back); a scan 2.93 instead of 1.77 (after_busy12). GpSimd's magnitude add of 1.82 took 5.33 across two scans. Masks reading PSUM kept their 0.68.
- Behind a stand of TensorE of 1.7 to 3.1 us the score matmuls came wholly or in part at 1.2 GHz (4.9 to 6.3 us for 3.2) in most cases and not in all: after_again had both groups at 3.27 in one stretch, 3.1 us from the end of the first to the start of the second, after_short_add 3.27 and 6.31 at the same distance.
- An activation with a bias column took 0.93 us against 0.83 without one (profile of after).
